# Reciprocals of the softmax sums: from TensorE transposes to a write and two broadcast reads through DRAM

**Profile.** The page is one execution under the profiler, slowest core; times in us unless marked ns, Lnnn a source line. Parts: engine busy times, 40 slices in busy tenths (PEclk is TensorE's granted clock), DMA queues, the critical chain, the costliest instruction groups (busy, mean ns, idle before and its releaser), DMA issues.

```text
span 559.1 us, 10397 instructions
## 1 busy us (share of the span) xinstructions
PE 530.6 (95%) x3489; PEld 437.2 (78%) x3490; DVE 374.3 (67%) x681; ACT 287.1 (51%) x505; POOL 148.4 (27%) x138
## 2 busy tenths in 40 slices
PE   3979999999999999899998998999999999999994
PEld 1967777776767677667986788999999999999993
DVE  6696878797979788889986601464747656555552
ACT  3556777777777777686534220433535333334330
POOL 1478172736454551304001440000000000010000
PEclk9979999999999999999999999999999999999999
DMA  8624423233333206003934136418372364554641
GB/s 311 220 85 142 141 86 142 86 141 86 128 100 115 57 1 208 2 1 117 332 100 151 75 133 234 145 56 292 111 265 77 144 220 165 192 203 167 227 156 34
DMA packets 34356, 78.96 MB, mean 141 GB/s; under 512 B 4751, under 2 KB 6799, under 8 KB 34320
## 3 DMA queue, kind: packets, MB, share of 16 engines
q1 hardware_dynamic: 29392, 67.27, 36.0%
q0 software_dynamic: 2240, 6.31, 3.0%
q10 hardware_dynamic: 2688, 4.93, 2.8%
HBM read 63.52 MB, written 12.88 MB: 137 GB/s over the span
## 4 chain that ended last, share of the span: by engine, by line
PE 88%; DVE 3%; issue 3%; DMA 3%; ACT 1%; POOL 0%; SPq 0%; POOLq 0%; DVEq 0%; ACTq 0%
PE sq L1067 20%; PE pv L889 12%; PE misc L871 11%; PE pv L1080 5%; PE pv L1079 5%; PE pv L1084 5%; PE sq L860 3%; PE sq L861 3%; PE st L860 3%; PE st L861 3%; DMA qk<-in_qkT 2%; PE misc L1057 1%; DVE sums L1190 1%; PE st L958 1%; PE sq L958 1%
## 5 line engine op out<-in xcount | busy, mean ns | idle before, releaser
L1067 PEld LDWEIGHTS sq<-rowsT,w_sb 128*128 128x128 f32 x1024 | 116.7, 192 | 2.7 <-DVE rowsT L1383 1.6
L1067 PE MATMUL sq<-rowsT,w_sb 128*128 128x128 f32 x1024 | 117.0, 275 | 1.3 <-DVE rowsT L1383 1.3
L650 ACT ACTIVATE prob<-prob,row_min 128x768 f32<-128x768 f32 x96 | 89.4, 931 | 15.3 <-DVE prob L1178 15.0
L871 PEld LDWEIGHTS misc<-ident,prob 128*128 128x128 f32 x576 | 66.2, 143 | 32.7 <-issue 17.1
L871 PE MATMUL misc<-ident,prob 128*128 128x128 f32 x576 | 83.1, 281 | 5.7 <-ACT probT L642 2.9
L1298 DVE TENSOR_TENSOR w_lo<-w_in,w_hi 128x1024 fp32r<-128x1024 f32 x64 | 74.5, 1220 | 5.9 <-ACT w_hi L756 5.4
L1185 DVE COPY probT<-misc 128x384 f32<-128x384 f32 x96 | 53.4, 556 | 36.8 <-PE misc L871 36.4
L788 ACT ACTIVATE hidden_hi<-sq 128x512 fp32r<-128x512 f32 x32 | 19.2, 598 | 113.1 <-PE sq L1067 113.1
L889 PE MATMUL pv<-probT,v_tok 128*64 128x384 f32 x384 | 72.3, 497 | 2.9 <-ACT lg_tok L629 1.6
L756 ACT ACTIVATE w_hi<-w_in 128x1024 fp32r<-128x1024 f32 x64 | 63.0, 1049 | 21.3 <-DMA w_in<-in_w 11.7
L642 ACT ACTIVATE probT<-misc 128x384 f32<-128x384 f32 x96 | 46.8, 488 | 48.7 <-PE misc L871 48.4
(11 more groups left out here) (209 smaller groups left out, 873.5 us busy)
## 6 DMA issues: line engine op xcount, KB each, us to landing
w_in<-in_w SPq DMA_DIRECT2D x32, 512.0 KB, 4.6
w_sb<-in_w SPq DMA_DIRECT2D x32, 512.0 KB, 3.4
qk<-in_qkT SPq DMA_DIRECT2D x8, 768.0 KB, 5.6
qq<-in_qqT SPq DMA_DIRECT2D x8, 768.0 KB, 4.4
kk<-in_kkT SPq DMA_DIRECT2D x8, 768.0 KB, 5.9
scattered<-blank SPq DMA_DIRECT2D x21, 257.0 KB, 6.3
rows_in<-scattered ACTq DMA_DIRECT2D x18, 257.0 KB, 3.8
v_tok<-in_v SPq DMA_DIRECT2D x16, 192.0 KB, 2.5
```

The lines of the kernel that those rows point to most:

```text
L650: act.activation(p[:, :], p[:, :], ACT.Exp, scale=-1.0, bias=row_min[:, u % KEPT_MIN:u % KEPT_MIN + 1], accum_out=sums[k % 2][:, 2 * (j % ...
L871: mm = pe.transpose(misc[:, g, cols(j)], prob[u % KEPT][:, cols(3 * g + j)], ident[:, :])
L1067: mm = pe.matmul(banks[f // 4][:, (f % 4) * P:(f % 4 + 1) * P], w1_sb[r][:, c, f * P:(f + 1) * P], rowsT[:, c, :], start=(c == 0), stop=(c ...
```

**Starting point.**

| | before |
|---|---|
| median of 3 runs | 560.87 us (560.54 to 562.52) |
| the profiled execution | 560.81 us, span 559.1 us, granted clock 0.992 |
| PE busy, whole span | 530.6 us (95%) |
| DVE, ACT busy, whole span | 374.3 us (67%), 287.1 us (51%) |
| 110 to 150 us: PE, DVE, ACT busy of 40 | 39.41, 33.57, 29.46 us |
| 150 to 190 us: PE, DVE, ACT busy of 40 | 39.55, 33.19, 30.63 us |
| L898, the transposes of inverse_wide (48), busy | 7.9 us |
| qA<-hot (SPq, 96 KB): issue, then landing | 0.52 us; 2.1 us |
| kA<-hot (SPq, 96 KB): issue, then landing | 0.59 us; 2.2 us |
| conv_sb<-in_conv_wT: landing after the issue's start | 7.6 us |

**Task.**

```python
def _attn_ref(q, k, v, centroids):            # B 2, H 8, S 768, D 64, 16 clusters
    ...
    mask = q_assign[:, :, :, None] == k_assign[:, :, None, :]
    scores = scale * np.matmul(q, k.transpose(0, 1, 3, 2))
    scores = np.where(mask, scores, -1000000000.0)
    scores = scores - np.max(scores, axis=-1, keepdims=True)
    attn = np.exp(scores)
    attn = attn / (np.sum(attn, axis=-1, keepdims=True) + 1e-09)
    return np.matmul(attn, v)
def _moe_ref(x, w_val, conv_w, w_out):        # D 512, 5 taps
    ...
    gate = 1.0 / (1.0 + np.exp(-gate_pre))    # gate_pre: causal convolution of x
    return gate * (x @ w_val) @ w_out
def _moe2_ref(x, w_gate, w_local, w1, w2):    # 8 experts, hidden 1024
    ...
    out[b, s] = p[e] * (np.maximum(x[b, s] @ w1[e], 0.0) @ w2[e])
```

**Change tried.**

`inverse_wide`, `widen`, `copy_shares` and TensorE's `share` go. `put_shares`, in ScalarE's program, writes the 128 x 6 reciprocals to a DRAM tensor `by_query` as 6 x 128 (one value at a time); `spread_shares`, issued by ScalarE four units later (by SyncE for the last group), waits for that and reads the rows back by two DMAs, each broadcast over 64 partitions, into `shares`. `take_x` and its place are as before. TensorE's waits for the copies of the shares become waits for `take_x` or go.

```diff
--- before.py
+++ after.py
@@ -59,8 +59,8 @@
 ODD_X_AT = 6
 ODD_INVERSE_AT = 0
 EVEN_INVERSE_AT = 6
-ODD_SHARE_AT = 2
-EVEN_SHARE_AT = 8
+ODD_SHARE_AT = 4
+EVEN_SHARE_AT = 10
 TAP_AT = 6
 X_HI_ORDER = (0, 2, 4, 6, 1, 3, 5, 7)
 X_HI_AT = {0: (4, 6), 2: (1, 3, 5)}
@@ -98,6 +98,8 @@
             return ctx.enter_context(nc.semaphore(name))
 
 
+
+        by_query = nc.dram_tensor("by_query", [2, IN_GROUP, P], F32, kind="Internal").ap()
         scattered = nc.dram_tensor("scattered", [(NBLK + TT + 1) * P, ROW], F32, kind="Internal").ap()
 
         ident = sb("ident", [P, P])
@@ -186,7 +188,6 @@
         assert 8 * S + 4 * T * HALF <= 4 * FT * DM
         sums = [sb(f"sums{i}", [P, IN_GROUP]) for i in range(2)]
         inverse = sb("inverse", [P, IN_GROUP])
-        inverse_wide = sb("inverse_wide", [P, IN_GROUP, D])
         shares = [sb(f"shares{i}", [P, HALF]) for i in range(2)]
         assert nc.sbuf_base <= gate_start, (nc.sbuf_base, gate_start)
         ctx.close()
@@ -286,9 +287,8 @@
         right_copied = sem("right_copied")
         pv_done = sem("pv_done")
         inverse_ready = sem("inverse_ready")
-        wide_ready = sem("wide_ready")
-        shares_ready = sem("shares_ready")
-        shares_copied = sem("shares_copied")
+        by_query_out = sem("by_query_out")
+        shares_in = sem("shares_in")
         x_ready = sem("x_ready")
         dve = sem("dve")
         choice_chain = sem("choice_chain")
@@ -366,6 +366,15 @@
 
             return misc[:, 1, 0:HALF] if n == 1 else pv[:, 1, 0:HALF]
 
+        def spread_shares(eng, k):
+
+            eng.wait_ge(by_query_out, 16 * (k + 1))
+            wait_past(eng, x_ready, k - 1)
+            for a in range(2):
+                eng.dma_start(shares[k % 2][a * D:(a + 1) * D, :].rearrange("d (j p) -> d j p", p=P),
+                              by_query[k % 2, a::2].partition_broadcast(D))\
+                   .then_inc(shares_in, 16)
+
         def s_bank(u):
             return (s_q, s_t)[u % 2]
 
@@ -471,6 +480,7 @@
 
             for w, tile, here in ((w_val, w_val_sb, w_val_in), (w_out, w_out_sb, w_out_in)):
                 sp.dma_start(tile[:, :, :], w.rearrange("(c p) n -> p c n", p=P)).then_inc(here, 16)
+            spread_shares(sp, GROUPS - 1)
             sp.wait_ge(x_ready, 2 * STEPS)
             load_w2(0)
             sp.wait_ge(blank_ready, 2)
@@ -651,11 +661,11 @@
                                bias=row_min[:, u % KEPT_MIN:u % KEPT_MIN + 1],
                                accum_out=sums[k % 2][:, 2 * (j % 3) + j // 3:2 * (j % 3) + j // 3 + 1]).then_inc(prob_ready, 1)
 
-            def widen(k):
+            def put_shares(k):
                 act.wait_ge(inverse_ready, k + 1)
-                wait_past(act, shares_ready, k)
-                act.activation(inverse_wide[:, :, :], inverse[:, :, None].to_broadcast([P, IN_GROUP, D]),
-                               ACT.Copy).then_inc(wide_ready, 1)
+                wait_past(act, shares_in, 32 * (k - 1))
+                act.dma_start(by_query[k % 2].rearrange("m p -> p m"), inverse[:, :],
+                              allow_slow_non_contiguous=True).then_inc(by_query_out, 16)
 
             def tap(n):
 
@@ -673,10 +683,6 @@
                 act.wait_ge(x_ready, 2 * (n + 1))
                 act.activation(x_hi[:, c, b, :], xT[:, c, b, PAD:], ACT.Copy).then_inc(x_hi_ready, 1)
 
-            def copy_shares(k):
-                act.wait_ge(shares_ready, k + 1)
-                wait_past(act, x_ready, k - 1)
-                act.activation(shares[k % 2][:, :], pv[:, (k + 1) % 2, 0:HALF], ACT.Copy).then_inc(shares_copied, 1)
 
 
             act.wait_ge(qq_in, 16)
@@ -710,17 +716,17 @@
                                    pv[:, 0, 0:CT * D].rearrange("p (c e) -> p c e", c=CT)[:, :, 0:BLK],
                                    ACT.Copy).then_inc(out_gates_copied, 1)
                 if i == ODD_INVERSE_AT and n > 0:
-                    widen(2 * n - 1)
+                    put_shares(2 * n - 1)
                 if i == LOGITS_TURN_AT and 0 < n < STEPS - 1:
                     copy_lg(n + 1)
-                if i == ODD_SHARE_AT and n > 0:
-                    copy_shares(2 * n - 1)
+                if i == ODD_SHARE_AT and 0 < n < STEPS:
+                    spread_shares(act, 2 * n - 1)
                 if i == EVEN_INVERSE_AT and n < STEPS:
-                    widen(2 * n)
+                    put_shares(2 * n)
                 if i == ONEHOT_AT and n + 1 < STEPS:
                     copy_hot(n + 1)
                 if i == EVEN_SHARE_AT:
-                    copy_shares(2 * n)
+                    spread_shares(act, 2 * n)
                 if i == LOGITS_AT and n + 2 < STEPS:
                     copy_lgT(n + 2)
                 if n == STEPS:
@@ -814,7 +820,7 @@
                 h, r = n // 2, n % 2
                 pe.wait_ge(qk_in[r], 16 * (n // 2 + 1))
                 if n >= 2:
-                    pe.wait_ge(shares_copied, 2 * (n - 2) + 1)
+                    wait_past(pe, x_ready, 2 * (n - 2))
                 for g in range(2):
                     for a in range(2):
                         k = 2 * g + a
@@ -833,7 +839,7 @@
                 if n == 1:
                     pe.wait_ge(out_gates_copied, 1)
                 if n >= 2:
-                    pe.wait_ge(shares_copied, 2 * (n - 1))
+                    wait_past(pe, x_ready, 2 * n - 3)
                 view = pv[:, 0 if n else 1, :].bitcast(BF16)
                 for t in range(T):
                     mm = pe.transpose(view[:, cols(t)], onehot[:, t % 3, t // 3].rearrange("p a s c -> p (a s c)"),
@@ -878,7 +884,6 @@
                     pe.wait_ge(left_copied, IN_GROUP * (k + 1))
                     pe.wait_ge(right_copied, IN_GROUP * (k + 1))
                     wait_past(pe, x_ready, k - 1)
-                    wait_past(pe, shares_copied, k)
                     if k % 2 == 0:
                         pe.wait_ge(v_in[n % 2], 32 * (n // 2 + 1))
                         if n + 1 < STEPS:
@@ -889,15 +894,6 @@
                     mm = pe.matmul(pv[a * D:(a + 1) * D, k % 2, 0:HALF], v_tok[n % 2][:, a, j, :],
                                    probT[k % 2][a][:, j, :], start=(j == 0), stop=(j == T - 1), skip_group_check=True)
                 mm.then_inc(pv_done, 1)
-
-            def share(k):
-
-                pe.wait_ge(wide_ready, k + 1)
-                wait_past(pe, x_ready, k)
-                for j in range(3):
-                    mm = pe.transpose(pv[:, (k + 1) % 2, cols(j)],
-                                      inverse_wide[:, 2 * j:2 * j + 2, :].rearrange("p a d -> p (a d)"), ident[:, :])
-                mm.then_inc(shares_ready, 1)
 
             pe.wait_ge(cent_w_ready, 2)
             clusters(0)
@@ -923,12 +919,8 @@
                     turn(u + 1 - TURN_LAG)
                 if n == 0 and i in WEIGH_AT:
                     weigh_out_gates(2 + WEIGH_AT.index(i))
-                if i == ODD_SHARE_AT and n > 0:
-                    share(2 * n - 1)
                 if i == ONEHOT_AT and n + 1 < STEPS:
                     turn_onehot(n + 1)
-                if i == EVEN_SHARE_AT:
-                    share(2 * n)
                 if i == LOGITS_AT and n + 2 < STEPS:
                     clusters(n + 2)
 
@@ -1189,7 +1181,7 @@
                 eng.wait_ge(prob_ready, IN_GROUP * (k + 1))
                 eng.tensor_scalar(sums[k % 2][:, :], sums[k % 2][:, :], 1e-9, None, ALU.add).then_inc(norm_chain, 1)
                 eng.wait_ge(norm_chain, k + 1)
-                wait_past(eng, wide_ready, k)
+                wait_past(eng, by_query_out, 16 * k)
                 eng.reciprocal(inverse[:, :], sums[k % 2][:, :]).then_inc(inverse_ready, 1)
 
             def conv(n, k):
@@ -1213,7 +1205,7 @@
             def take_x(k):
                 n, g = k // 2, k % 2
                 eng.wait_ge(pv_done, T * (k + 1))
-                eng.wait_ge(shares_copied, k + 1)
+                eng.wait_ge(shares_in, 32 * (k + 1))
                 eng.tensor_tensor(xT[:, n // 2, n % 2, PAD + g * HALF:PAD + (g + 1) * HALF], pv[:, k % 2, 0:HALF],
                                   shares[k % 2][:, :], ALU.mult).then_inc(x_ready, 1)
 
```

**After the run.** The kernel now needs 9.7% more time.

| | before | after |
|---|---|---|
| median of 6 runs each | 561.34 us (560.38 to 562.65) | 616.02 us (612.72 to 620.23) |
| ratio, 95% interval | | 1.0973 (1.0945 to 1.1002) |
| profiled execution: span, granted clock | 559.1 us, 0.992 | 611.8 us, 0.961 |
| last `take_x` (the attention is complete) | 257.74 us | 310.02 us |
| 28 to 250 us: PE, DVE, ACT busy of 222 | 214.5, 181.2, 158.9 us | 184.5, 151.4, 120.7 us |

The account below looks back on a forecast made before the run. TensorE was taken to set the pace during the attention. The sum was 560.9 - 6.5 (transposes) + 3 (ScalarE's load) + 2.5 (the end) = 559.9 us; predicted 560 us, range 553 to 570.

Parts of the forecast that it names:

- Taking 48 transposes off TensorE gains 6.5 us: TensorE in the attention: 7.9 us busy removed, pipelined, 0.35 to 0.5 us per three transposes, 6.5 us gained over 16 groups.
- The write's issue takes ScalarE 1.5 us, as that of conv_sb did: ScalarE per group: three DMA issues replace 1.0 us of widening and copy; 0.4 us charged to each of 8 steps, 3 us.
- The write takes 4 to 6 us, the reads 2 to 3 us: Round trip through DRAM: fits in four units, 9.6 us, and the two units it is given, except at the end.
- At the end the product comes 3 us later: Last group: write, wait, two issues and landing move the product from 257.74 to about 260.7 us; 2.5 us charged.
- The strongest way to the slower side: Write takes conv_sb's 7.6 us or more; ScalarE and VectorE wait, 0.8 us per 16 groups, 572 us; slower by over 0.5%: 0.38.

**Why the prediction was wrong.**

The forecast was 560 us, no change that counts, with a range up to 570; the kernel took 616.02 us against 561.34.

**The main cause** is the write of the 768 reciprocals as single 4-byte values to neighbouring addresses in DRAM. Written so, the 3 KB take 8.4 us to land when no load of a next step is beside them (issue at 297.22 us, the queue that waits goes on at 305.58) and 10.7 us in a group in mid-attention. As 128 pieces of 24 bytes, with everything else of the changed kernel in place, the write took 1.4 us, and the last product of the attention came at 255.0 us instead of 310.0. With the write alone and no reads, 4-byte pieces next to each other gave 280.8 us, the same pieces 512 bytes apart 253.7 us. That rules out the number of pieces by itself and the round trip as such. It takes both, many pieces of 4 bytes and their places next to each other: far apart they were cheap, and so were fewer and larger ones into the same 3 KB.

**How it costs the time.** The write holds up the transfers beside it. In one stretch of 6.5 us, with such a write and two loads of 768 KB on their way, the DMA engines moved 24 GB/s, where the kernel before moves 242 GB/s for the same loads; after the write had landed it was 336 GB/s. The loads of v landed in 6.2 us instead of 2.5, those of q and k in 7.2 to 10.6 us instead of 4.4 to 5.9, the broadcast reads in up to 12.1 us. VectorE then waited 37.3 us for the shares in 8 products, as each engine works in order its copies and caps stood behind it, ScalarE and TensorE ran dry, and TensorE's granted clock was lower after these pauses (0.92 instead of 0.98 between 28 and 250 us; after one pause of 5.91 us it was 0.50, the lower of its two levels, and the score matmuls came every 0.32 us instead of 0.18). Matmul busy time rose by 10.1 us with 7.9 us of matmuls taken out. The Trainium skill, "DMA: Bandwidth & Descriptors", section "Issuing engines are not separate DMA queues", says that transfers issued from ScalarE, SyncE and GpSimd run on the same 16 DMA engines and interleave. The traces agree: with the write as the only addition, issued by ScalarE, SyncE's loads of v landed in 5.0 us instead of 2.5.

**Step by step.**

- "Taking 48 transposes off TensorE gains 6.5 us." Right in kind, a little high: with neither write nor reads the last product came 5.3 us earlier.
- "The write's issue takes ScalarE 1.5 us, as that of conv_sb did; ScalarE carries 1 to 1.5 us more per group; 3 us lost." Too high per group: the write's issue took 0.37 us, the two reads 0.59 and 0.63 us, together 1.6 us against 1.0 us for the widening and the copy. The issue time of one transfer in small pieces was no measure of another's. The size of the loss was near all the same: with the write in 24-byte pieces, and all issues and waits kept, the last product came 2.6 us later than with neither write nor reads (255.0 against 252.4).
- "The write takes 4 to 6 us, the reads 2 to 3 us, and both fit in their places except at the end." This is the step that failed, in two ways. First, the write took 8.4 us or more, and the four units that it was given are about 8 us, not 9.6 (181.16 us to 189.27 with the 24-byte pieces); the 4 to 6 us rested on no row, and the nearest row that the prediction had, conv_sb, had 7.6 us. The reads alone, with no write made, landed in 3.3 us. In one group of the changed kernel the way from the reciprocal to the product took 22 us, where it had been 13.4. Second, and this is the greater part, it weighed the round trip only by whether its own waits fit, and put its effect on all other transfers at nothing. That effect alone, with the write made and hardly anyone waiting for it, moved the last product by 28.4 us (280.8 against 252.4), and by 57.4 us with reads that don't wait for the write (309.8).
- "At the end the product comes 3 us later." It came 8.0 us later after its reciprocal (13.0 against 5.0 us). With the 24-byte pieces it was 5.2 us, so this loss too was that of the 4-byte write.
- "The strongest way to the slower side: the write takes 7.6 us or more, ScalarE and VectorE stand, 572 us." The duration was near, the price was not, and even these 572 us lay outside the range. It counted only waits for the write itself, 0.8 us in each group. But with the reads made independent of the write the kernel still took 613.79 us.

A small misreading carries nothing: TensorE's busy time between 110 and 190 us was 39.41 and 39.55 of 40 us, not up to 39.7.

The Trainium skill, "DMA: Bandwidth & Descriptors", section "Specifications", gives 512 bytes as the least transfer for line rate, below which a DMA engine reads, modifies and writes. The runs show that small size by itself was not the cost here: 4-byte pieces apart landed in 2.3 us (median), and the loads of v beside them in 2.6 us. What in the memory path makes neighbouring small writes slow wasn't told apart. Only one distance, 512 bytes, was tried, which also spreads the write over 128 times the addresses, and the profile counts the same bytes in HBM either way (63.26 MB read, 12.67 MB written).

**What to carry to other kernels.**

A transfer is priced by its pieces and by where they land: a transposing write of 3 KB in single values, side by side in DRAM, took longer than a load of 768 KB (8.4 us against 4.4 to 5.9) and slowed such loads too, so read the landing times of all transfers after such a change. If the layout must change, write whole rows and look for the transposition elsewhere. No run here is such a repair: the 24-byte pieces bring the shares in another order, and the pieces 512 bytes apart were never read back. For a chain through a waiting queue, count the stretch between issue and use in the timeline and leave it room for a crowded landing, not a quiet one.

**What the runs showed of the hardware.**

- 768 writes of 4 bytes to 3 KB of DRAM landed in 8.4 to 8.9 us; 768 writes of 4 bytes to places 512 bytes apart in 2.4 us; 128 writes of 24 bytes to the same 3 KB in 1.4 us (each in the last group).
- The writing queue's own share hides this: it was busy 3.7% of the DMA engines' span with the pieces side by side and 3.9% with them apart, while the other queue, which moved the same 67.27 MB, rose to 44.0% from 37.7%. The time shows up in the records of the transfers that are held up.
- The issue of the 768 pieces took ScalarE 0.37 us side by side and apart alike; issue time told nothing of landing time.
